# Recurrent attention and two expert layers: the bonus moved to GpSimd, three input buffers, r and k loaded twice

## The diff under test

The bonus no longer goes through VectorE's product, TensorE and ScalarE's copy. r and k are loaded a second time with tokens on partitions (`rk_rows`, 128 x 2 x 576 fp32 for a group, 4.7 MB in all), and GpSimd multiplies them, multiplies by u and sums over the 48 channels with six additions, each step waiting for the one before. w, rk and v get three buffers in place of two, later loads of w and rk leave out the padding rows, and v is loaded without padding. The output rows of attention are stored in three pieces in place of four, and 6 quarters of expert weights in place of 8 are issued in the stage. `in_slot` now lies in the memory of A. Expert 3 is loaded only after the first gather has landed, VectorE reads its loop bounds between its first weight remainders, and TensorE gets some more idle-time matmuls (23 + 4 in place of 18 at the start, 3 after each gates table).

```diff
-            wt = [att(f"wt{p}", [P, WROW]) for p in range(2)]
-            rkt = [att(f"rkt{p}", [P, 2, S]) for p in range(2)]
-            vt = [att(f"vt{p}", [P, CH, 2, HALF]) for p in range(2)]
+            wt = [att(f"wt{p}", [P, WROW]) for p in range(NIN)]
+            rkt = [att(f"rkt{p}", [P, 2, S]) for p in range(NIN)]
+            vt = [att(f"vt{p}", [P, HD * CH + HALF - D]) for p in range(NIN)]
...
             def load_w(g):
-                sp.dma_start(wt[g % 2][:, :], wseg[g]).then_inc(w_loaded_in[g % 2], 16)
+                if g < NIN:
+                    sp.dma_start(wt[g % NIN][:, :], wseg[g]).then_inc(w_loaded_in[g % NIN], 32)
+                else:
+                    for rows in halves:
+                        sp.dma_start(wt[g % NIN][rows, :], wseg[g, rows, :]).then_inc(w_loaded_in[g % NIN], 16)
             def load_rk(g):
-                sp.dma_start(rkt[g % 2][:, :, :], rk_in[g]).then_inc(rk_loaded[g % 2], 16)
+                if g < NIN:
+                    sp.dma_start(rkt[g % NIN][:, :, :], rk_in[g]).then_inc(rk_loaded[g % NIN], 32)
+                else:
+                    for rows in halves:
+                        sp.dma_start(rkt[g % NIN][rows, :, :], rk_in[g, rows, :, :]).then_inc(rk_loaded[g % NIN], 16)
+            def load_rkr(g):
+                sp.dma_start(rkr[g % 2][:, :, :], rows_in_rk[g]).then_inc(rkr_loaded[g % 2], 16)
...
+            for g in range(NIN):
                 load_w(g)
+                if g < 2:
+                    load_rkr(g)
...
+            quarters = 2 * (NSLOT - 1)
+            for g in range(NG):
+                if g + NIN < NG:
+                    sp.wait_ge(scanned, g + 1)
+                    load_w(g + NIN)
+                    sp.wait_ge(qk_ready, 2 * g + 2)
+                    load_rk(g + NIN)
+                if g + 2 < NG:
+                    sp.wait_ge(bonus_made, g + 1)
+                    load_rkr(g + 2)
+                if g == GB:
+                    store_x(0, slice(0, GB // 2))
+                if g == NG - 1:
+                    store_x(1, slice(0, GB // 4))
+                for i in range(quarters * g // NG, quarters * (g + 1) // NG):
+                    load_quarter(i)
+                sp.wait_ge(sums_filled, 2 * g + 2)
+                if g + NIN < NG:
+                    load_v(g + NIN)
+            store_x(1, slice(GB // 4, GB // 2))
+            for i in range(quarters, 4 * (NSLOT - 1)):
...
+            sp.wait_ge(x_in[0], 16)
+            load_expert(sp, NSLOT - 1)
             for n in range(NSLOT, 2 * E):
...
+            chain_n = [0]
+            def chained(ins):
+                chain_n[0] += 1
+                ins.then_inc(bonus_chain, 1)
+                pool.wait_ge(bonus_chain, chain_n[0])
+            def bonus(g):
+                r, k = rkr[g % 2][:, 0, :], rkr[g % 2][:, 1, :]
+                pool.wait_ge(rkr_loaded[g % 2], 16 * (g // 2) + 16)
+                chained(nc.gpsimd.tensor_tensor(r, r, k, ALU.mult))
+                by_chunk = r.rearrange("t (c n) -> t c n", c=CH)
+                chained(nc.gpsimd.tensor_tensor(by_chunk, by_chunk, urow[:, g % GB, :].unsqueeze(1).to_broadcast([P, CH, HD]),
+                                                ALU.mult))
+                by_head = r.rearrange("t (c h d) -> t c h d", c=CH, h=2)
+                left = D
+                while left % 2 == 0:
+                    left //= 2
+                    chained(nc.gpsimd.tensor_tensor(by_head[:, :, :, 0:left], by_head[:, :, :, 0:left],
+                                                    by_head[:, :, :, left:2 * left], ALU.add))
+                for d in range(1, left - 1):
+                    chained(nc.gpsimd.tensor_tensor(by_head[:, :, :, 0], by_head[:, :, :, 0], by_head[:, :, :, d], ALU.add))
+                if g >= 2:
+                    pool.wait_ge(diag_set, 2 * (g - 2) + 2)
+                nc.gpsimd.tensor_tensor(C[g % 2][:], by_head[:, :, :, 0], by_head[:, :, :, left - 1], ALU.add
+                                        ).then_inc(bonus_made, 1)
+            pool.wait_ge(u_loaded, 16)
+            bonus(0)
...
+            for g in range(1, NG):
+                bonus(g)
...
-            def bonus_columns(g):
-                act.wait_ge(bonus_filled, g + 1)
-                if g:
-                    act.wait_ge(diag_set, 2 * g)
-                nc.scalar.activation(C[:].rearrange("t c h -> t (c h)"),
-                                     bank[4][:, CC:CC + UW * CH].rearrange("t (c n) -> t c n", c=CH)[:, :, 0:2],
-                                     ACT.Copy).then_inc(c_evac, 1)
             def diagonals(g, f):
                 if g == 0:
                     act.wait_ge(ident_set, 1)
-                act.wait_ge(c_evac, g + 1)
+                act.wait_ge(bonus_made, g + 1)
...
-            def bonus(g):
-                pe.wait_ge(qk_ready, 3 * g + 1)
-                if g:
-                    pe.wait_ge(kt_evac, g)
-                    pe.wait_ge(c_evac, g)
-                for c in range(CH):
-                    ins = nc.tensor.matmul(bank[4][:, CC + UW * c:CC + UW * (c + 1)].rearrange("t (r h) -> t r h", h=2),
-                                           rk[g % 2][:, c, :],
-                                           usel[:, g % GB, :].unsqueeze(1).to_broadcast([P, UR, 2]), start=True, stop=True)
-                ins.then_inc(bonus_filled, 1)
...
-            def products(g):
-                dve.wait_ge(rk_loaded[g % 2], 16 * (g // 2) + 16)
-                nc.vector.tensor_tensor(natural(rk[g % 2]),
-                                        rkt[g % 2][:, 0, :].rearrange("d (f c i) -> d f c i", f=2, c=CH),
-                                        rkt[g % 2][:, 1, :].rearrange("d (f c i) -> d f c i", f=2, c=CH), ALU.mult
-                                        ).then_inc(qk_ready, 1)
...
+                dve.wait_ge(ctl_ready[m], 1)
                 s = slot_of(0)
                 w1_low(s, 0, 0)
+                blocks = dve.value_load(ctl[m][0:1, CUM, E:E + 1], min_val=2, max_val=NBLK + 1)
+                last = dve.value_load(ctl[m][0:1, CUM, E + 2:E + 3], min_val=1, max_val=NBLK - 1)
                 w1_low(s, 0, 1)
+                count = dve.value_load(ctl[m][0:1, CUM, E + 1:E + 2], min_val=1, max_val=NBLK)
                 gates_out()
```

More of the change, by code:

```diff
@@ L13, with rwkv_moe_moe @@
 P = 128
-def rwkv_moe_moe(nc, dims, wseg, rk_in, v_in, wg_in, u_in, modality_id, modality_bias, w1_a, w2_a,
+def rwkv_moe_moe(nc, dims, wseg, rk_in, rows_in_rk, v_in, wg_in, u_in, modality_id, modality_bias, w1_a, w2_a,
                  wg_b, w1_b, w2_b, capacity, out):
@@ L46, in rwkv_moe_moe @@
     WROW = wseg.shape[2]
-    UR = 32
+    NIN = 3
     assert S % P == 0 and CH == 2 * CF and E % NSLOT == 0 and D <= HALF
@@ L64, in rwkv_moe_moe @@
         lg_ps = bank[7]
-        KT4, CC, UW = D * CH, 0, 2 * UR
-        assert KT4 + P <= 512 and CC + UW * CH <= 512 and 8 * UR <= 512 and CF * DG <= CF * P
+        KT4 = D * CH
+        assert KT4 + P <= 512 and CF * DG <= CF * P
         rk_ps, tab_ps, gate_ps = bank[6], bank[5], bank[5][:, 2 * NTAB:5 * NTAB]
@@ L74, in rwkv_moe_moe @@
         A = sb("A", [P, 2, 2, CF, P])
-        usel = sb("usel", [P, GB, 2])
+        urow = sb("urow", [P, GB, HD])
         lg_part = sb("lg_part", [P, B, CH, E, GB + 1])
@@ L113, in rwkv_moe_moe @@
         ctl = [sb(f"ctl{m}", [P, 3, NTAB], I32) for m in range(2)]
-        in_slot = sb("in_slot", [P, NT, P], BF16)
+        in_slot = A[:].rearrange("p a b c t -> p (a b c) t").bitcast(BF16)[:, :, 0:P]
+        assert 4 * CF == NT
         in_blk = sb("in_blk", [P, NT, NTAB], BF16)
@@ L143, in rwkv_moe_moe @@
             K = [att(f"K{p}", [P, CH, P]) for p in range(2)]
-            rk = [att(f"rk{p}", [P, CH, P]) for p in range(2)]
+            rkr = [att(f"rkr{p}", [P, 2, CH * HD]) for p in range(2)]
             step_decay = att("step_decay", [P, CH - 1])
@@ L148, in rwkv_moe_moe @@
             states = att("states", [P, D, CH])
-            C = att("C", [P, CH, 2])
+            C = [att(f"C{p}", [P, CH, 2]) for p in range(2)]
             sums = [att(f"sums{f}", [P, CF * P]) for f in range(2)]
-            out_pair = [att(f"out_pair{z}", [P, CH, 2, HD]) for z in range(2)]
+            out_rows = att("out_rows", [P, CH, GB, HD])
         HI, LO = 0, 1
@@ L160, in rwkv_moe_moe @@
         hT = [hT_hi[:], sb("hT_lo", [P, KF, P], F32R)[:]]
-        w_loaded_in = [sem(f"w_in{p}") for p in range(2)]
-        rk_loaded = [sem(f"rk_in{p}") for p in range(2)]
-        v_loaded = [sem(f"v_in{p}") for p in range(2)]
+        w_loaded_in = [sem(f"w_in{p}") for p in range(NIN)]
+        rk_loaded = [sem(f"rk_in{p}") for p in range(NIN)]
+        v_loaded = [sem(f"v_in{p}") for p in range(NIN)]
         const_loaded = sem("const_loaded")
@@ L186, in rwkv_moe_moe @@
         state_ready = sem("state_ready")
-        bonus_filled = sem("bonus_filled")
-        c_evac = sem("c_evac")
+        rkr_loaded = [sem(f"rkr_in{p}") for p in range(2)]
```

(85 more changed lines are left out.)

11 lines of the change are left out of this document (2 added, 9 removed).

## What the kernel has to compute

```python
for t in range(S):
    kt, vt, rt, wt = (k[:, :, t], v[:, :, t], r[:, :, t], w[:, :, t])
    cur = np.einsum('bhd,bhe->bhde', u[None] * kt, vt)          # the bonus
    y[:, :, t] = np.einsum('bhd,bhde->bhe', rt, state + cur)
    state = wt[:, :, :, None] * state + np.einsum('bhd,bhe->bhde', kt, vt)
...
# expert layer: logits = x @ w_gate (+ bias), e = argmax, gate = softmax at e
h = np.maximum(x[mask] @ w1[e], 0.0)
out[mask] = gate_w[mask, None] * (h @ w2[e])
# the second layer keeps at most `capacity` tokens of each expert
```

## Baseline

| what | us |
| --- | --- |
| median of 3 runs (lowest, highest) | 462.79 (456.16, 465.93) |
| the profiled execution; its span | 460.93; 459.2 |
| attention ends (last copy of rows) | 88.9 |
| state scan of groups 0, 1, 4, 6 begins | 16.5, 25.6, 55.7, 75.7 |
| 30 to 45 us: TensorE, VectorE, ScalarE busy | 14.85, 14.76, 10.93 of 15 |
| bonus columns of group 0 copied by ScalarE | 10.70 to 10.88 |
| first matmul of the first expert block | 105.4 |
| VectorE idle before its first weight remainder | 1.98 |
| GpSimd's select of 128 x 128 on the tile `earlier` | 0.29 |

### Profiler output for the unedited kernel

One profiled execution on the slowest core, in us unless ns is written; L12 is line 12 of the kernel. 1 busy time (PEld: TensorE's weight loads), 2 busy tenths in 40 slices (PEclk: granted clock), 3 DMA queues, 4 the chain that ended last, 5 costly groups with the idle time before them and its releaser, 6 DMA issues.

```text
span 459.2 us, 9146 instructions
## 1 busy us (share of the span) xinstructions
PE 419.7 (91%) x2824; PEld 353.7 (77%) x2824; DVE 365.4 (80%) x525; ACT 330.4 (72%) x556; POOL 118.1 (26%) x147
## 2 busy tenths in 40 slices
PE   7899899778999999999999744999999999999991
PEld 3788788637888888888888622788888888888881
DVE  7999798678888888888888156788888888888870
ACT  1776567436888888888887203698998998999860
POOL 4000000012332222222222202133444454444440
PEclk9999889978999999999999968799999999999997
DMA  8577667397810047671100046686767765001000
GB/s 283 179 276 279 266 229 250 125 376 244 284 45 25 25 163 243 218 272 61 35 31 18 18 155 211 239 291 200 284 221 263 259 209 174 12 32 35 22 17 5
DMA packets 39042, 75.42 MB, mean 164 GB/s; under 512 B 7236, under 2 KB 26782, under 8 KB 39024
## 3 DMA queue, kind: packets, MB, share of 16 engines
q1 hardware_dynamic: 33376, 65.59, 42.2%
q0 software_dynamic: 4096, 9.55, 6.2%
q10 hardware_dynamic: 1552, 0.05, 0.2%
HBM read 70.04 MB, written 8.31 MB: 171 GB/s over the span
## 4 chain that ended last, share of the span: by engine, by line
PE 74%; DMA 10%; DVE 8%; issue 2%; ACT 2%; SPq 1%; ACTq 0%; POOL 0%; DVEq 0%; POOLq 0%
PE bank L851 20%; PE bank L817 19%; PE bank L828 9%; PE bank L856 9%; PE bank L835 7%; DMA rkt<-in_rk_dram 4%; PE bank L790 2%; PE bank L804 2%; DMA w2s<-in_moe_w_dram 2%; DMA xrow<-x_rows,tok 1%; DMA w1s<-in_moe_w_dram 1%; PE bank L717 1%; DVE A L964 1%; PE bank L797 1%; PE bank L710 1%
## 5 line engine op out<-in xcount | busy, mean ns | idle before, releaser
L1138 DVE TENSOR_TENSOR w_parts<-w1s,w_parts 128x1536 fp32r<-128x1536 f32 x60 | 105.4, 1759 | 45.8 <-ACT w_parts L576 45.8
L1146 DVE TENSOR_TENSOR w_parts<-w2s,w_parts 128x768 fp32r<-128x768 f32 x120 | 108.0, 957 | 0.0
L576 ACT ACTIVATE w_parts<-w1s 128x1536 fp32r x60 | 88.7, 1481 | 21.2 <-SPq L332 12.5
L817 PE MATMUL bank<-w_parts,xT_hi 128*128 128x512 f32 x360 | 99.1, 406 | 3.8 <-ACT xT_hi L590 3.8
L851 PE MATMUL bank<-w_parts,hT_hi 128*128 128x384 f32 x480 | 96.3, 342 | 0.5
L583 ACT ACTIVATE w_parts<-w2s 128x768 fp32r x120 | 94.6, 837 | 2.7
L851 PEld LDWEIGHTS bank<-w_parts,hT_hi 128*128 128x128 f32 x480 | 82.5, 188 | 7.3 <-issue 7.2
L817 PEld LDWEIGHTS bank<-w_parts,xT_hi 128*128 128x128 f32 x360 | 68.3, 194 | 16.9 <-issue 3.6
L828 PE MATMUL bank<-w_parts,xT_lo 128*128 128x512 f32 x180 | 53.5, 406 | 0.0
L856 PE MATMUL bank<-w_parts,hT_lo 128*128 128x384 f32 x240 | 51.3, 334 | 0.0
L612 ACT ACTIVATE h<-bank 128x512 f32<-128x512 f32 x60 | 35.8, 597 | 20.4 <-PE bank L828 19.3
(11 more groups left out here) (143 smaller groups left out, 504.3 us busy)
## 6 DMA issues: line engine op xcount, KB each, us to landing
w1s<-in_moe_w_dram SPq DMA_DIRECT2D x14, 1536.0 KB, 6.9
w2s<-in_moe_w_dram SPq DMA_DIRECT2D x14, 1536.0 KB, 7.1
rkt<-in_rk_dram SPq DMA_DIRECT2D x8, 768.0 KB, 7.4
wt<-in_w_dram SPq DMA_DIRECT2D x8, 416.0 KB, 5.9
vt<-in_v_dram SPq DMA_DIRECT2D x8, 384.0 KB, 3.6
w1s<-in_moe_w_dram SPq DMA_DIRECT2D x4, 768.0 KB, 5.6
w2s<-in_moe_w_dram SPq DMA_DIRECT2D x4, 768.0 KB, 6.7
x_rows<-out_pair SPq DMA_DIRECT2D x4, 576.0 KB, 4.6
```

What stands on the lines that cost most here:

```text
L576: nc.scalar.activation(w1c[:, HI, :, cols], w1s[:, bass.ds(s, 1), :, cols].rearrange("p a k n -> p (a k) n"), ACT.Copy).then_inc(w1_hi[m], 1)
L817: nc.tensor.matmul(h_ps[f][:], xT[HI][:, q, :], w1c[:, z, q, cols], start=(q == 0 and z == HI), stop=False)
L1138: nc.vector.tensor_tensor(w1c[:, LO, :, cols], w1s[:, bass.ds(s, 1), :, cols].rearrange("p a k n -> p (a k) n"), w1c[:, HI, :, cols].bitca ...
L1146: nc.vector.tensor_tensor(w2c[:, LO, ks, :].rearrange("p k n -> p (k n)"), w2s[:, bass.ds(s, 1), ks, :].rearrange("p a k n -> p (a k n)"), ...
```

## Timing with the edit

Change in run time: +2.8%.

The changed kernel takes 475.71 us (471.25 to 479.37) against 462.0 us of the kernel before (four runs of each); the ratio is 1.0276, 95% interval 1.0204 to 1.0347. It is slower by about 2.8%, where a gain of 1% was forecast and 466 us was the top of the range. The profiled execution took 472.72 us, its span is 471.0 us.

The account below looks back on a forecast made before the run. The prediction took VectorE and TensorE, both full, to bound the attention stage; -9 + 5 + 2 - 2 gave -4 to -5 us from 462.8 or 460.9, about 457, taken as 456.5 us, range 448 to 466.

Parts of the forecast that it names:

- the removed work: Attention stage: VectorE's products (7.6 us) and TensorE's 96 bonus matmuls (11.9 us busy) go; undisturbed, the stage loses 8 to 10 us.
- the waits for r and k: Attention stage: VectorE idle 4.2 us in all before the products; three buffers should remove most of it.
- the size of the hold-up: Attention stage: VectorE's scans, keys and queries wait for part of GpSimd's work, 0.6 us a group, 5 us in all.
- 3 to 4 had been estimated: GpSimd in the attention stage: eight chained operations a group, about 1,700 elements a partition, estimated at 3 to 4 us.
- The late first bonus: Start of attention: first bonus later than 10.9 us, since its own load stands ahead and eight steps follow; 2 us added.
- the rival: Whole kernel: GpSimd holds VectorE up in full, extra 4.7 MB of loads delay others, 468 us; slower by over 2%: 0.13.
- The 2 us behind the stage: Behind attention: one expert held back until the first gather lands, VectorE's first weight remainder nearly 2 us sooner; 2 us saved.
- -9 + 5 + 2 - 2: After attention: stage gain, VectorE's hold-up, later first bonus and saving behind the stage, together -4 to -5 us.
- The strongest opposing case: Whole kernel: every GpSimd operation holds VectorE up in full, 2 us or more a group, loads delay others; 468 us.

## Looking back

### Why the prediction was wrong

The main cause of the loss is GpSimd's arithmetic on operands in SBUF: it makes VectorE wait, and its first result comes late. Two measurements show it. On a kernel with the old bonus put back, which took 459.4 us, GpSimd's eight steps a group were added with nobody waiting for their result: it took 475.2 us, ratio 1.0390 instead of 1.0008, and its first groups 12.5 us instead of 9.1. Eight memsets a group in their place, which read nothing, left it at 1.0050. And in the changed kernel itself, the state scan of group 5 starts at 73.0 us; with seven of the eight steps left out and all loads and waits kept, it starts at 61.8 us, as with the old bonus (62.0).

Point by point:

- The prediction said that VectorE and TensorE bound the stage, and that the removed work (VectorE's products, 96 matmuls) with the waits for r and k is worth 8 to 10 us. No run shows such a gain. With the old bonus and seven of GpSimd's eight steps both gone, the first three groups took 26.0 us instead of 27.3, and then 9.7 us a group, with GpSimd's one remaining step waiting for the second load of r and k, so that group 5 came no earlier. At the rate of the first three groups, eight would save 3.6 us, as an estimate.
- It counted the waits for r and k (4.2 us) as a rule that three buffers would end. They were one execution's: a second profile of the kernel before shows 0.5 us, and with three buffers and the old bonus the kernel takes 459.4 us against 459.5.
- The step that failed first is the size of the hold-up, put at "0.6 us a group, 5 us in all" on VectorE. The mechanism was named rightly, from a select that lasted as long as the scan beside it, and its price was then a guess. In the changed kernel VectorE's operations on two SBUF operands got 11.5 us longer, 1.4 us a group; with the steps beside the old bonus 17 us. GpSimd is busy 58.8 us in all, 7.35 a group, where 3 to 4 had been estimated; the first eight steps, with little beside them, took 7.0 us. Two scans of 0.95 us took 1.99 and 2.12, each ending 0.83 us behind GpSimd's step: the two engines take turns. The Trainium skill, in "SBUF — State Buffer", section "SBUF: two separate sides", calls the port pair that VectorE and GpSimd share an exclusive lock held for a whole instruction, and counts VectorE's operations with two SBUF inputs against GpSimd operations that read SBUF. The runs agree on both counts: the turns above, and memsets of GpSimd, which read nothing, that left the scans at 0.95 us.
- The late first bonus was put at 2 us. The state scan of group 0 came 5.6 us later (22.0 against 16.4 us). The load of u, 7.26 us from issue to landing, is not what costs this: with the same load and seven steps left out, group 0 came at 16.3 us. It is the length of the eight chained steps, which took until 16.6 us.
- The second load of r and k, 4.7 MB, had no term in the sum and stood only in the rival. Loaded and not used, beside the old bonus, it cost 1.7%, about 8 us (interval of the ratio 1.0079 to 1.0269): 4 us ahead of group 0, 2.8 us in the first group at the low clock, and a wait for a store of rows that was 10.9 us under way. In the changed kernel nobody waits for that store, so this price can't simply be added there.
- The 2 us behind the stage did not come. One expert was held back for the first gather, but it took 6.56 us (6.36 before), for 4.6 MB of other weights were still being loaded; it takes 3.17 us when they are held back too. From the last rows of attention to the first expert matmul the changed kernel needs 16.7 us, the kernel before 16.5.

The sum was -9 + 5 + 2 - 2. Measured by the profiles, from the kernel with only the bonus put back (span 456.6 us) to the changed one (471.0 us): group 0 comes 5.5 us later, five groups more take 5.4 us longer, the rest of the stage 4.3 us, and behind the stage 0.8 us are won back. Without the seven steps group 0 and the five groups cost nothing; the rest of the stage then took 7.9 us longer, for the wait on the store. How the last 4.3 us split between arithmetic and loads is open. From 73.7 to 80.1 us the chain that ended last is scans, keys and queries of VectorE at up to 2.0 us each, and behind them TensorE at a granted clock of 0.50.

The total of the kernel without the seven steps, 458.0 us, says less than it seems: it computes other rows, and its routing gave the experts one block of tokens fewer, worth 9.2 us.

The strongest opposing case, named as 468 us, had the right mechanisms: GpSimd's steps hold VectorE up (it said in full and 2 us or more a group, measured were 1.4 in the changed kernel and 2.1 beside the old bonus), and the loads delay others. It was still too mild: its 468 us were about 11 us above the forecast, and the measured 475.7 us are 19 above it.

Open is how much the granted clock took: 0.50 from 20 to 35 us in the changed kernel, where a TensorE stage of 24 score matmuls takes 2.86 us instead of 1.56. The loss does not need it: between 43 and 73 us the clock was 1.00 and a group took 10.0 us instead of 9.1, and with the steps beside the old bonus a group of 12.5 us lies wholly at 1.00. More idle-time matmuls moved the fall from 11 to past 20 us, and did not change the time.

### What to carry to other kernels

Elementwise work on two SBUF operands is not taken off a busy VectorE for nothing by giving it to GpSimd. What left VectorE was 0.95 us a group; what came were 7.35 us of GpSimd steps, and these made VectorE's remaining two-operand operations 1.4 us a group longer. Here the stretch was a fifth to a quarter of GpSimd's busy time (11.5 of 58.8 us, 17 of 66 us). Where a trace shows one short operation of GpSimd that lasted as long as its neighbour on VectorE, price the hold-up in both directions, and the length of a chain of steps whose result is waited for.

Before a wait for a load is counted as a gain, see whether a second profile of the same kernel has it. And where an experiment leaves out arithmetic, see whether the data-dependent part behind it still does the same work: one block of tokens fewer looked here like 9.2 us of gain.

### What the hardware showed that was not expected

- GpSimd's steps of only 12 elements took 0.21 us at their shortest and up to 0.97 us beside VectorE: a short operation waits until VectorE's operation is over (one of 12 elements at 64.88 us ended 0.06 us behind VectorE's keys), so its own length says little of what it takes. That smaller steps would or wouldn't help as a whole, no run shows.
- TensorE at its lower clock can become the bound and stay there for a while: in the profiled execution with only the product on GpSimd the granted clock was 0.54 from 12 to 60 us while TensorE was busy 97% of the time, with groups of 12 to 16 us; then it returned to 1.00 and they took 8.6 to 9.9 us.
- An indirect gather of 128 rows took 3.17 us on idle queues and 6.2 to 6.7 us behind weight loads.
